# Two-layer MLP behind a 2-D Fourier transform: the output copy one chunk sooner, a new order of loads and of engine work ahead of the MLP, and the last output in two halves

**Profiler page.** One profiled execution on the slowest core, in us unless ns is written; L12 is line 12 of the kernel. 1 busy time (PEld: TensorE's weight loads), 2 busy tenths in 40 slices (PEclk: granted clock), 3 DMA queues, 4 the chain that ended last, 5 costly groups with the idle time before them and its releaser, 6 DMA issues.

```text
span 1972.0 us, 21409 instructions
## 1 busy us (share of the span) xinstructions
PE 1934.6 (98%) x8500; PEld 1599.5 (81%) x8500; DVE 1433.4 (73%) x1663; ACT 1262.3 (64%) x1318; POOL 0.2 (0%) x4
## 2 busy tenths in 40 slices
PE   6999999999999999999999999999999999999998
PEld 5777888888788888888888888888888888888887
DVE  6878876876877777676787687677677777677665
ACT  4766755765765676576676576567567667567654
POOL 0000000000000000000000000000000000000000
PEclk9899999999999999999999999999999999999999
DMA  9451103112211210300021221110000000000000
GB/s 332 180 165 43 38 35 108 48 46 100 72 51 66 85 51 22 108 1 6 22 64 40 91 70 51 66 53 6 11 22 6 9 24 6 0 16 7 1 11 22
DMA packets 36228, 106.08 MB, mean 54 GB/s; under 512 B 3544, under 2 KB 14040, under 8 KB 35680
## 3 DMA queue, kind: packets, MB, share of 16 engines
q1 hardware_dynamic: 35904, 95.43, 14.2%
q10 hardware_dynamic: 224, 9.29, 1.4%
HBM read 86.17 MB, written 27.82 MB: 58 GB/s over the span
## 4 chain that ended last, share of the span: by engine, by line
PE 92%; ACT 3%; DVE 3%; DMA 1%; issue 1%; SPq 1%; ACTq 0%
PE ps L875 92%; DMA wst<-w1i 1%; ACT u L646 1%; ACT u L651 1%; ACT osb L595 1%; DVE kbuf L836 1%; DVE u L841 0%; DVE u L842 0%; ACT tab_even L512 0%; SPq L341 0%; DVE u L846 0%; DVE gh L806 0%; ACT kbuf L656 0%; DVE wo L738 0%; DVE eo L782 0%
## 5 line engine op out<-in xcount | busy, mean ns | idle before, releaser
L875 PE MATMUL ps<-gh,wo 128*128 128x502 f32 x4608 | 1127.8, 393 | 12.5 <-ACT osb L595 7.4
L875 PEld LDWEIGHTS ps<-gh,wo 128*128 128x128 f32 x4608 | 871.5, 189 | 206.4 <-ACT osb L595 12.2
L875 PE MATMUL ps<-y,wi 128*128 128x502 f32 x2304 | 555.3, 390 | 1.9 <-DVE u L859 1.9
L875 PEld LDWEIGHTS ps<-y,wi 128*128 128x128 f32 x2304 | 434.3, 189 | 90.3 <-DVE u L859 2.3
L846 DVE TENSOR_TENSOR u<-kbuf,ps 128x1004 f32<-128x1004 int32 x192 | 230.5, 1201 | 349.7 <-ACT kbuf L656 349.7
L806 DVE TENSOR_TENSOR gh<-u,gh 128x1004 fp32r<-128x1004 f32 x384 | 460.0, 1198 | 3.2 <-ACT u L651 2.1
L656 ACT ACTIVATE kbuf<-ps 128x1004 int32<-128x1004 f32 x192 | 193.7, 1009 | 351.6 <-PE ps L875 350.6
L646 ACT ACTIVATE u<-u 128x1004 f32<-128x1004 f32 x192 | 200.9, 1046 | 175.3 <-DVE u L842 174.4
L875 PE MATMUL ps<-eo,weo 128*128 128x502 f32 x1152 | 294.7, 391 | 2.8 <-DVE eo L782 1.6
L875 PEld LDWEIGHTS ps<-eo,weo 128*128 128x128 f32 x1152 | 217.6, 189 | 49.7 <-issue 2.4
L668 ACT ACTIVATE u<-u 128x1004 f32<-128x1004 f32 x192 | 200.5, 1044 | 65.4 <-DVE u L846 65.4
(11 more groups left out here) (69 smaller groups left out, 336.4 us busy)
## 6 DMA issues: line engine op xcount, KB each, us to landing
ring<-scratch_t SPq DMA_DIRECT2D x72, 378.0 KB, 3.9
xin<-x SPq DMA_DIRECT2D x36, 512.0 KB, 3.3
out<-osb SPq DMA_DIRECT2D x24, 502.0 KB, 3.7
scratch_t<-tables ACTq DMA_DIRECT2D x2, 4536.0 KB, 17.1
raw<-scratch_eo SPq DMA_DIRECT2D x11, 502.0 KB, 4.8
scratch_eo<-est SPq DMA_DIRECT2D x14, 376.5 KB
stage_t<-tables SPq DMA_DIRECT2D x6, 756.0 KB, 16.3
tab_odd<-scratch_t SPq DMA_DIRECT2D x2, 2268.0 KB, 12.6
```

What stands on the lines that cost most here:

```text
L875: op = pe.matmul(out_, a, b, start=start and i == 0, stop=stop and i == len(todo) - 1)
```

**Starting point.**

| what | value |
|---|---|
| time, median of 3 | 1974.27 us |
| profiled execution: its own time; span | 1973.74 us; 1972.0 us |
| TensorE matmul busy | 1934.6 us, 98% of the span |
| VectorE busy; ScalarE busy | 1433.4 us, 73%; 1262.3 us, 64% |
| chain that ended last, share of TensorE | 92% |
| TensorE waits for the copy to `osb` | 7.4 us in 11 waits, longest 0.7 us |
| TensorE's first matmul starts | 14.47 us |
| DMA engines busy, 0 to 20 and 20 to 40 us | 0.90 and 1.05 (mean busy share as printed) |
| median time from issue to landing of `ab` | 3.7 us |
| granted TensorE clock, 0-20, 20-40, 40-60, 60-80, 80-100 us | 1.00, 0.91, 0.85, 0.89, 1.00 |
| granted clock, 140 to 1960 us | 1.00 |

**Computes.**

```python
def reference(x, w_in1, w_out1, w_in2, w_out2):          # x: 4 x 3008 x 256, float32
    y = fft(fft(x, axis=1), axis=2).real                 # 4 x 3008 x 256
    y = y.reshape(12032, 256)
    h = y @ w_in1                                        # 256 -> 2048
    g = np.maximum(h, 0) ** 2
    y = g @ w_out1                                       # 2048 -> 256
    h = y @ w_in2                                        # 256 -> 2048
    return (h * np.cos(h)) @ w_out2                      # 2048 -> 256
```

**Patch.** It moves `take_output(t-1, 0)` from the start of chunk 2 of the ups to behind the Relu of chunk 1. It splits the very last output into two halves, each copied and stored by itself, with a semaphore that TensorE raises after the first half. Ahead of the MLP it reorders the loads on SyncE (`cin` and the first weight quarter before `x0`; the last weight quarter before the last three tables), reorders ScalarE's and VectorE's work, moves the work of the weight splits two chunks later and the odd-row splits one chunk later, puts the last `weo_low` behind the first chunk's VectorE work, and gives the early products other PSUM banks.

```diff
...
 NM = NF // 2
 WP = 512
 WQ = FF // WP
+W3 = 3 * WP // P
 BANK = 512
 EW = KP + 1
 
...
 
     ps = [ctx.enter_context(nc.psum_tensor(f"ps{i}", [P, 2, BANK], F32)) for i in range(4)]
 
-    wps, w128ps, early = [ps[2], ps[3], ps[0], ps[0]], ps[1][:, 1, BANK - 2 * NF:], [ps[3], ps[1], ps[2]]
+    wps, w128ps, early = [ps[2], ps[3], ps[1], ps[1]], ps[0][:, 1, BANK - 2 * NF:], [ps[0], ps[2], ps[3]]
     yb, hb = ps[0:2], ps[2:4]
 
 
...
     g_hi, g_lo, g_used = sem("g_hi"), sem("g_lo"), sem("g_used")
     y1_sum, y1_hi, y1_lo = sem("y1_sum"), sem("y1_hi"), sem("y1_lo")
     y2_out, stored = sem("y2_out"), sem("stored")
+    half_done, half_out, half_stored = sem("half_done"), sem("half_out"), sem("half_stored")
 
     block = ctx.enter_context(nc.Block())
     items = schedule()
...
 
     def splits_in(it):
 
-        if it.kind == "up" and it.t == 0 and it.index + 2 < O2:
-            return [it.index + 2]
+        if it.kind == "up" and it.t == 0 and it.index:
+            return [it.index]
         if it.kind == "mix" and it.t == 0 and it.sign == 0:
             return range(O2 + 2 * it.index, min(O2 + 2 * it.index + 2, NW))
         return []
 
     def odd_step(it):
 
-        return it.index if it.kind == "up" and it.t == 0 and it.index < 2 else None
+        return it.index - 1 if it.kind == "up" and it.t == 0 and it.index in (1, 2) else None
 
     def splits_tile(it):
 
...
             sp.dma_start(out[sign, t].rearrange("h p k -> p h k"), osb[:, :, :]).then_inc(stored, 16)
 
         sp.dma_start(lx[:, :, :, :], x128).then_inc(lx_in, 16)
-        load_x0(0)
         sp.dma_start(cin[:, :], consts).then_inc(c_in, 16)
         load_w1(0)
+        load_x0(0)
+        load_w1(1)
         load_x0(1)
-        load_w1(1)
         load_w1(2)
         load_x0(2)
         for n in range(KT):
             load_even_table(n)
+        load_w1(3)
         for n in range(KT, 2 * KT):
             load_even_table(n)
-        load_w1(3)
         for n in range(4):
             load_split(n)
         store_rows(0)
...
                     load_ring(t, i)
                 store_rows(number[(*MADE_IN[t], 1)])
         store(NT - 1, 0)
-        store(NT - 1, 1)
+
+        sp.wait_ge(half_out, 1)
+        sp.dma_start(out[1, NT - 1, 0], osb[:, 0, :]).then_inc(half_stored, 16)
+        sp.wait_ge(y2_out, 2 * NT)
+        sp.dma_start(out[1, NT - 1, 1], osb[:, 1, :]).then_inc(stored, 16)
+        sp.wait_ge(half_stored, 16)
         sp.wait_ge(stored, 16 * 2 * NT)
 
     @block.scalar
...
             act.activation(to[:, n:2 * n if n > KP - n else KP], src[0:rows, 1, 0:KP - KP // 2],
                            ACT.Copy).then_inc(odd_copied, 1)
 
+        def w128_of(first, last):
+            return w128ps.rearrange("p (i o) -> p i o", o=2)[:, first:last, 0]
+
         def table_parts(n):
             act.wait_ge(t_in[n], 16)
             act.activation(tab_even[:, n, :, :, :], stage_t[:, n, :, :, :], ACT.Copy).then_inc(te_hi, 1)
...
         act.activation(lastc[0][:, 0:4 * KT * B], lfold[:, :, :, :].rearrange("p e t b -> p (e t b)"),
                        ACT.Copy).then_inc(last_hi, 1)
         w1_high(0)
+        w1_high(1)
         even_high(0)
-        w1_high(1)
-        even_high(1)
         w1_high(2)
         weo_high(0)
+        table_parts(0)
         weo_high(1)
-        table_parts(0)
-        even_high(2)
-        w1_high(3)
         table_parts(1)
+        even_high(1)
         table_parts(2)
         weo_high(2)
-        for n in range(KT, 2 * KT):
-            table_parts(n)
+        w1_high(3)
+        even_high(2)
+        table_parts(3)
+        copy_odd_rows(0)
+        table_parts(4)
+        table_parts(5)
 
         copy_tables(1)
-        copy_odd_rows(0)
         copy_odd_rows(1)
+        act.wait_ge(w_sum, 3)
+        act.activation(w128[:, 0:W3], w128_of(0, W3), ACT.Copy).then_inc(w128_out, 1)
         act.wait_ge(rows_out, 2)
         act.wait_ge(odd0, 2)
         act.activation(eo[0][:, 0, :], est0[:, 0, 0:T], ACT.Copy).then_inc(eo_hi, 1)
...
         split_high(0)
         act.wait_ge(rows_out, 3)
         act.activation(eo[0][:, 1, :], est0[:, 1, 0:T], ACT.Copy).then_inc(eo_hi, 1)
-        split_high(1)
         weo_high(3)
-        act.activation(w128[:, :], w128ps.rearrange("p (i o) -> p i o", o=2)[:, :, 0],
-                       ACT.Copy).then_inc(w128_out, 1)
+        act.activation(w128[:, W3:], w128_of(W3, NF), ACT.Copy).then_inc(w128_out, 1)
 
         half_pi = math.pi / 2
 
...
                 if pending is not None:
                     split_mix(pending)
                     pending = None
-                    take_output(NT - 1, 1)
+                    act.wait_ge(half_done, 1)
+                    act.wait_ge(stored, 16 * (2 * NT - 1))
+                    act.activation(osb[:, 0, :], yb[0][:, 0, 0:T], ACT.Copy).then_inc(half_out, 1)
+                    act.wait_ge(g_used, last_of["mix", NT - 1, 1] + 1)
+                    act.activation(osb[:, 1, :], yb[0][:, 1, 0:T], ACT.Copy).then_inc(y2_out, 1)
                 else:
                     act.wait_ge(split_lo, O2)
                     act.wait_ge(rows_done, number[0, 1, 1] + 1)
...
                 continue
             place = it.n % 2
             if it.index == 2:
-                if it.kind == "up" and it.t:
-                    take_output(it.t - 1, 0)
-                elif it.kind == "up":
+                if it.kind == "up":
                     pass
                 elif it.sign == 0 and it.t:
                     take_output(it.t - 1, 1)
...
                 side_work(it)
                 act.wait_ge(u_done, it.n + 1)
                 act.activation(u[:, place, :, :], u[:, place, :, :], ACT.Relu).then_inc(relued, 1)
+                if it.index == 1 and it.t:
+                    take_output(it.t - 1, 0)
                 if it.n >= 2:
                     act.wait_ge(g_used, it.n - 1)
                 act.wait_ge(relued, ups_to[it.n])
...
         dve.wait_ge(last_hi, 1)
         dve.tensor_tensor(lastc[1][:, 0:4 * KT * B], lfold[:, :, :, :].rearrange("p e t b -> p (e t b)"),
                           lastc[0][:, 0:4 * KT * B].bitcast(F32), ALU.subtract).then_inc(last_lo, 1)
+        w1_low(0)
         fold_first(0)
-        w1_low(0)
+        w1_low(1)
         even_low(0)
-        fold_first(1)
-        w1_low(1)
-        even_low(1)
         w1_low(2)
-        fold_first(2)
         dve.wait_ge(wsp_lo, 3)
         weo_low(0)
+        fold_first(1)
+        even_low(1)
+        fold_first(2)
         even_low(2)
         weo_low(1)
         w1_low(3)
-        take_rows(0)
         dve.wait_ge(wsp_lo, WQ)
         weo_low(2)
+        take_rows(0)
         take_rows(1)
         for phase in range(2):
             fold_odd(phase)
-        dve.wait_ge(eo_hi, 1)
-        dve.tensor_tensor(eo[1][:, 0, :], est0[:, 0, 0:T], eo[0][:, 0, :].bitcast(F32), ALU.subtract).then_inc(eo_lo, 1)
+        take_rows(2)
+        for phase in range(2):
+            dve.wait_ge(eo_hi, phase + 1)
+            dve.tensor_tensor(eo[1][:, phase, :], est0[:, phase, 0:T], eo[0][:, phase, :].bitcast(F32),
+                              ALU.subtract).then_inc(eo_lo, 1)
         split_low(0)
-        take_rows(2)
-        dve.wait_ge(eo_hi, 2)
-        dve.tensor_tensor(eo[1][:, 1, :], est0[:, 1, 0:T], eo[0][:, 1, :].bitcast(F32), ALU.subtract).then_inc(eo_lo, 1)
-        split_low(1)
-        weo_low(3)
 
         def tile_low(t):
             dve.wait_ge(eo_hi, t + 2)
...
             if it.kind == "up":
                 if it.index == 0:
                     dve.wait_ge(a_in, 16 * (it.t + 1))
-                if it.c == 0:
-                    dve.wait_ge(w128_out, 1)
+                if it.t == 0 and it.index in (0, W3):
+                    dve.wait_ge(w128_out, 1 if it.index == 0 else 2)
                 k = kbuf[:, place, 0, :]
                 dve.wait_ge(h_done, it.n + 1)
                 dve.scalar_tensor_tensor(out=k, in0=ab[:, :], scalar=w128[:, it.index:it.index + 1],
...
                     dve.wait_ge(g_lo, it.n - 1)
                 dve.tensor_tensor(u[:, place, 0, :], k, h[:, 1, 0:T], ALU.add)
                 dve.tensor_tensor(u[:, place, 1, :], k, h[:, 1, 0:T], ALU.subtract).then_inc(u_done, 1)
+                if it.c == 0:
+                    weo_low(3)
             else:
                 dve.wait_ge(copied, mixes_to[it.n])
                 dve.wait_ge(g_lo, it.n - 1)
...
                 pe.wait_ge(c_hi, 1)
             if q == 3:
                 pe.wait_ge(weo_lo, 3)
-                pe.wait_ge(rows_out, 2)
             for e in range(2):
                 lhs = [[cs[:, i, (2 * e + kt) * P:(2 * e + kt + 1) * P] for i in range(2)] for kt in range(2)]
                 three_passes(wps[q][:, e, :], lhs, [[w[:, q % 2, kt, :] for w in wsp] for kt in range(2)], True, True)
+            if q == 3:
+                pe.wait_ge(rows_out, 1)
+                pe.wait_ge(w128_out, 1)
             for i in range(WP // P):
```

(7 more changed lines are left out.)

**Estimate beforehand.** TensorE, busy for 98% of the span, was taken to bound the kernel. Terms of 10.9 + 8.5 + 0.5 = 19.9 us gave 1954.5 us, shaded to 1956 for small waits, with a range from 1950 to 1964.

**Outcome.** Faster: a run takes 0.63% less time than it did.

The kernel after took 1961.83 us (median of 4 runs, 1961.42 to 1961.96) against 1974.21 us for the kernel before on the same chips (4 runs, 1974.05 to 1974.43). The ratio is 0.9937, with a 95% interval of 0.9920 to 0.9954: 12.4 us less.

What follows compares the result with a forecast made beforehand.

Steps and rivals of the forecast that it cites:

- The head: Up to the first down product: sooner weight quarters bring that product to about 50; 8.5 us less, from 4 to 12.
- Tile starts: Start of each tile but the first: sooner copy spares TensorE's wait, 0.99 us for eleven tiles, 10.9 us less.
- The end: Last output of the kernel: half of the 1.01 us copy is hidden, 0.5 us less.
- The feared slowdown: Late splits, first tile stalled by loads: head loses 15 us, tiles give 7, about 1982 us; slower by over 0.2%: 0.03.

**Why the prediction was right in direction and range, and why its middle was 6 us low.**

The main cause of the 12.4 us (1974.21 to 1961.83) is the copy of the finished sum, moved behind the Relu of chunk 1. TensorE waited 0.67 us for it in each of eleven tiles before and nowhere after; with that move alone the kernel took 1963.01 us, 10.9 less (its trace puts about 10 of them in the tiles), and with all of the change but this move it took 1972.02. In the traces the move is worth 0.90 to 0.91 us at each start, 9.9 us.

That 1961.83 fell into the range of 1950 to 1964 is owed to this term and to the width of the range. The head gave 0.8 us, below the 4 to 12 us that the forecast itself allowed for it; with 0.8 in its place the forecast's own sum is 12.2 us, or 1962.1.

**Tile starts: forecast 10.9 us, measured 9.9.** The mechanism and the time of the copy were right: in the third tile it was forecast to fill 1.0 us from about 345.6, 0.6 us behind the start of chunk 2's up product, and in the kernel after it starts as soon as the Relu ends (343.90, 0.5 us behind that start). The Squares that it delays were not missed. The per-tile price was slightly high: 5.08 us with the wait was compared with 4.09 us, the period from chunk 1 to chunk 2, while the period from chunk 2 to chunk 3 is 4.18 us once the wait is gone. That makes 0.90 us in place of 0.99.

**The head: forecast 8.5 us, measured 0.8 in the trace; this is the step that failed.** The forecast said that row product 0 would be ready at 33 and that "the same 10 us for the round trip through memory" would follow, so that `ab` would land at 43. It was ready at 36.5, 3.5 us later: TensorE and ScalarE had done their part at 33.2, but VectorE, busy without a break of over 0.2 us since 19.3, came to it at 35.38, behind the folds and three splits of weights, one of them put ahead by the change itself. And the round trip took 14.5 us instead of 10 (9.50 for a store of 11.8 KB and 4.97 for the load, 4.4 us more). Together they put the landing at 51.0, where it had been before (51.1, from the issue at 47.38 and 3.7 us, which is the time of this first load; the median of all twelve loads of `ab` is 3.3). The third part, the vector work from the landing to the first down product, was forecast at 6.6 us and took 6.4. A duration from the old trace was carried to a new place in time, and it was a duration of traffic: the 4.5 MB copy of the odd table was in flight from 32.5 to 49.4 us. The sooner the store was issued, the more of that copy was still ahead of it: in the kernel before it was issued 10.2 us behind the copy and took 6.3 us, in the kernel after 4.0 us behind it and took 9.5. With the copy held back until the first vector work was done the store took 1.6 us, `ab` landed at 40.8, and the kernel took 1956.36 us; with half of it held back the store took 4.4 us. With three 256 KB loads taken from in front of the store instead, it still took 9.4 us. That the copy is the cause is shown; how it delays the store, by its bytes or by the size of its packets, is open, since the half copy also went in smaller packets (18 KB in place of 48). The trace had shown the copy (issued at 30.8, landed after 17.4 us), and the time from the store's issue to the load's, 6.3 us for 11.8 KB, was the sign that was overlooked.

The old head had a second bound at the same time: VectorE's program came to the first chunk at 51.6 even with `ab` landed at 46.0, and holding the table copy back on the old order gained nothing (1975.03 us). The change took one of two bounds away; it was worth 0.8 us alone, and 5.5 to 7.2 us more came when the other was also removed.

The Trainium skill, page "DMA: Bandwidth & Descriptors", section "Issuing engines are not separate DMA queues", says that transfers started by different engines run on the same 16 DMA engines and interleave. The trace agrees: SyncE's store of 11.8 KB, issued 4.0 us behind ScalarE's copy, was done at 46.0, while the copy landed at 49.4, so the two did run side by side; but the store took 9.5 us, where it took 1.6 without the copy.

**The clock was low at the first products.** In the kernel after TensorE stood idle for 6.30 us until 53.11, and its granted clock from 52 to 60 us was 0.50, the lower of its two levels (1.2 instead of 2.4 GHz). The windows of the kernel after (PE busy, PEld, DVE, ACT, POOL, then the clock):

```profile
48.00:52.00 4.00, 0.00 (x0) 0.00 (x0) 0.94 (x2) 0.00 (x0) 0.00 (x0) 0.72 0.88 228
52.00:56.00 4.00, 2.88 (x6) 1.83 (x6) 3.96 (x6) 2.88 (x3) 0.00 (x0) 0.50 0.24 92
56.00:60.00 4.00, 2.57 (x6) 2.14 (x7) 3.93 (x6) 3.97 (x6) 0.00 (x0) 0.50 0.27 75
```

Six matmuls at 53.11 took 2.88 us, where 1.52 is normal, and the first down product 5.39 us, where 2.9 is. The kernel before paid for the first down product too (also 5.39, after an idle time of only 2.78 us), so this adds little to the difference of the two, and that the long idle time brought the low clock is not shown.

**The end: forecast 0.5 us, measured 1.1.** The half copy was counted, and gave 0.6 us (1.01 to 0.59 us for the copy itself); the half store was not: copied in halves but stored as one transfer behind the second, the end came 6.9 us behind the start of the last down product instead of 6.46 (7.54 in the kernel before).

**The feared slowdown did not come.** The forecast's way to a slower kernel was that weight splits moved two chunks later come late. They would have shown as TensorE waits for `wo`; the kernel after has none.

**What to carry to other kernels.**

A copy that releases a PSUM bank belongs where its source is just finished and its reader not yet there; two more instructions ahead of it can cost the whole gain, so read the start of both in the trace. When a small transfer on the critical path takes several us, look for a large one in flight from any engine, and do not carry its duration to another place in time. Before a wait is priced, ask what would end last once it is gone: where two bounds lie within 1 us, taking one away gives that 1 us and no more.

**What the runs showed of the hardware.**

A store of 11.8 KB took 1.6, 4.4 and 9.5 us with 0, 2.27 and 4.5 MB of a copy within device memory issued some 4 us ahead of it by another engine. In five kernels with the whole copy 4 to 5 us ahead the store took 9.4 to 10.2 us (the two longest where it was issued latest, 4.7 and 5.0 us behind), and in three with the copy 10.2 us ahead it took 6.0 to 6.4. The 4.5 MB went in packets of 48 KB and 2.27 us, the 2.27 MB in packets of 18 KB and 0.75 us. The run that would part the two, the whole copy in small packets, was not made; nor was one with the store on another queue.

In one run with half the copy the granted clock stayed at 1.00 from 48 to 60 us although TensorE had been idle for 3.25 us ahead of its first down product, which took 3.08 us; with both the table copy and the stage loads held back it had fallen to 0.50 from 52 to 56 us after an idle time of 3.11 us, and the product took 5.39. So the first down product differs by over 2 us between near-equal kernels after near-equal idle times. The same shows within one kernel: with half the copy, two executions at a mean clock of 0.999 took 1954.0 us and two at 0.996 and 0.997 took 1956.2 and 1956.0. That is why differences of 1 us in this head are not read as caused.
